# Host-packed q, k, v and spatial weight, and an unrolled local attention in groups of three units

**Profiler page.** How to read it: one execution, slowest core, us unless ns; L and a number is a source line. 1 busy time by engine, 2 the same in 40 slices (tenths; PEclk the granted TensorE clock), 3 DMA queues, 4 the chain that set the end, 5 groups by cost and what they waited for, 6 DMA issues and landing times.

```text
span 538.3 us, 9233 instructions
## 1 busy us (share of the span) xinstructions
PE 513.2 (95%) x2988; PEld 439.9 (82%) x2988; DVE 235.6 (44%) x675; ACT 189.7 (35%) x499; POOL 121.2 (23%) x176
## 2 busy tenths in 40 slices
PE   2898999999999999999999999999997999999997
PEld 1776778877789988888888888888887989899996
DVE  6589988787526422123311142111388415503240
ACT  2576787777426411011201021100343312431221
POOL 2215585232304232213100030000067000310000
DMA  5855753353024321011000000002300010010002
GB/s 113 173 126 134 187 116 83 85 120 111 2 60 128 108 76 42 29 31 30 1 0 1 0 0 0 0 0 78 89 29 1 1 60 2 0 60 0 1 19 99
DMA packets 58768, 29.52 MB, mean 55 GB/s; under 512 B 50160, under 2 KB 51696, under 8 KB 58736
## 3 DMA queue, kind: packets, MB, share of 16 engines
q1 hardware_dynamic: 57168, 28.72, 20.0%
q10 hardware_dynamic: 1568, 0.39, 0.3%
HBM read 25.95 MB, written 3.15 MB: 54 GB/s over the span
## 4 chain that ended last, share of the span: by engine, by line
PE 83%; issue 5%; DVE 5%; ACT 4%; DMA 1%; DVEq 1%; ACTq 0%; SPq 0%
PE ps L441 23%; PE ps L443 23%; PE ps L442 23%; PE ps L1228 5%; PE ps L1258 4%; PE ps L1279 3%; ACT prob L663 2%; DVE score L937 1%; PE ps L1356 1%; DMA n_words<-in_n_local 1%; DVE qT L975 1%; DVE probT L951 1%; ACT qT L686 1%; ACT probT L654 1%; DVE X L964 0%
## 5 line engine op out<-in xcount | busy, mean ns | idle before, releaser
L1147 DVE SCALAR_TENSOR_TENSOR R_l<-ps,R_h 128x512 fp32r<-128x512 f32 x36 | 24.9, 692 | 133.9 <-ACT R_h L758 133.9
L758 ACT ACTIVATE R_h<-ps 128x512 fp32r<-128x512 f32 x36 | 21.5, 596 | 132.6 <-PE ps L443 132.6
L443 PE MATMUL ps<-UT_h,wc_l 128*128 (+1 forms) x144 | 56.0, 389 | 0.0
L442 PE MATMUL ps<-UT_l,wc_h 128*128 (+1 forms) x144 | 56.0, 389 | 0.0
L441 PE MATMUL ps<-UT_h,wc_h 128*128 (+1 forms) x144 | 56.0, 389 | 0.0
L663 ACT ACTIVATE prob<-score,neg_max 128x256 f32<-128x256 f32 x96 | 47.9, 500 | 20.2 <-DVE neg_max L937 19.4
L618 POOL TENSOR_TENSOR UT_l<-xsum,UT_h 128x512 f32 (+1 forms) x12 | 16.5, 1384 | 136.2 <-ACT UT_h L749 136.2
L937 DVE CUSTOM_DVE_ANT_0 score<-ps,bias 128x256 f32<-128x256 f32 x96 | 36.8, 420 | 12.1 <-PE ps L1258 10.7
L1258 PE MATMUL ps<-kA,qT 128*128 128x128 f32 x192 | 38.3, 282 | 2.7 <-DVE kA L987 2.7
L1228 PE MATMUL ps<-ident,prob 128*128 128x128 f32 x192 | 33.3, 282 | 5.6 <-ACT prob L663 4.4
L1258 PE MATMUL ps<-kT,qT 128*128 128x128 f32 x192 | 37.9, 280 | 0.0
(11 more groups left out here) (155 smaller groups left out, 1173.8 us busy)
## 6 DMA issues: line engine op xcount, KB each, us to landing
staged<-in_moe_w_ch SPq DMA_DIRECT2D x19, 256.0 KB, 2.9
qraw<-in_q SPq DMA_DIRECT2D x16, 192.0 KB, 3.5
vB<-in_v SPq DMA_DIRECT2D x16, 192.0 KB, 2.8
out<-out_sb SPq DMA_DIRECT2D x12, 256.0 KB, 2.0
kraw<-in_k SPq DMA_DIRECT2D x14, 192.0 KB, 3.8
staged<-in_moe_w_spatial SPq DMA_DIRECT2D x6, 384.0 KB, 3.0
staged<-in_moe_w_in SPq DMA_DIRECT2D x8, 256.0 KB, 2.7
vA<-in_v SPq DMA_DIRECT2D x16, 120.0 KB, 2.6
```

Source lines behind the costliest of these rows:

```text
L442: pe.matmul(o, a[0], b[1], start=False, stop=False, skip_group_check=True)
L443: return pe.matmul(o, a[1], b[0], start=False, stop=stop, skip_group_check=True)
L758: act.activation(R[0][:, f % 3, :], ps[:, 4 + f % 4, :], ACT.Relu).then_inc(ring_hi, 1)
L1147: dve.scalar_tensor_tensor(out=R[1][:, f % 3, :], in0=ps[:, 4 + f % 4, :], scalar=0.0, in1=R[0][:, f % 3, :].bitcast(F32), op0=ALU.max, op ...
```

**Timings so far.**

| | us |
|---|---|
| median of 3 runs | 543.34 (541.08 to 543.45) |
| span of the profiled execution | 538.3 |
| PE busy | 513.2 (95%) |
| DVE, ACT, POOL busy | 235.6, 189.7, 121.2 |
| attention, first scores to last of its matmuls | 15.3 to 144 |
| first spatial matmul | 408.9 |
| data read / written | 25.95 MB / 3.15 MB |

**Reference program.**

```python
scores = scale * np.matmul(q, k.transpose(0, 1, 3, 2))          # q, k, v: (2, 8, 768, 64)
keep = is_global | is_local
scores = np.where(keep, scores + bias, -1e9)
a = softmax(scores);  attn = a @ v                              # -> x: (2, 768, 512)

h = np.maximum(xt @ w_tok1, 0.0) @ w_tok2                       # over tokens, 768 -> 256 -> 768
u = x + h.transpose(0, 2, 1)
x = u + np.maximum(u @ w_ch1, 0.0) @ w_ch2                      # 512 -> 1536 -> 512

h = np.maximum(x @ w_in, 0.0);  u, v = h[..., :512], h[..., 512:]
v_s = np.einsum('ts,bsd->btd', w_spatial, layernorm(v)) + b_spatial[None, :, None]
out = (u * v_s) @ w_out
```

**Modification.**

- The host hands over q, k, v packed: `q_pairs` (64 rows of one head, 64 of the other, by 768 queries), `k_pairs` (the same rows, and for each tile its 256 key columns ready), `v_pairs` (the values of both key blocks). A pair is three DMAs, 0.39, 0.79 and 0.79 MB, into `qT`, `kk`, `vv`. All transposes, strided copies, zeroings and `kA` for q and k are gone.
- A unit's scores are two products over 64 rows with 256 columns, each head on its half of the rows, into a bank of its own.
- The four transposed blocks of probabilities go into one bank (two banks alternate) and are copied by one instruction of 512 columns, by ACT for unit 0 of a group of three, by DVE for the others.
- Copying the output, turning it, adding the epsilon, inverting, writing X and splitting it is done once for three units.
- The attention is straight code. Pairs run sample by sample. All eight heads' biases are built at the start, six of them by POOL, which also makes the test of the counts.
- All eleven early weight pieces are issued right behind the loads of pairs 0 and 1.
- The spatial weight comes transposed in nine pieces of 512 columns, which are split like any weight (ACT high, DVE low) at new places in the order: no transposes, no PSUM.

```diff
@@ sync engine
-                def load_pair(hp, b):
-                    n = 2 * hp + b
-                    sp.wait_ge(prep_ready, 3 * n)
-                    load_raw(sp, q, qraw, hp, b)
-                    load_raw(sp, k, kraw, hp, b)
-                    sp.wait_ge(o_ready, NT * (n - 1))
-                    load_v(hp, b)
+            def load_qk(n):
+                buf, b, hp = n % 2, n // HP, n % HP
+                sp.dma_start(qT[:, buf, :], qp[b, hp, :, :]).then_inc(qk_landed[buf], 16)
+                sp.dma_start(kk[:, buf, :, :], kp[b, hp, :, :, :]).then_inc(qk_landed[buf], 16)
+
+            def load_v(n):
+                buf, b, hp = n % 2, n // HP, n % HP
+                sp.dma_start(vv[:, buf, :, :, :, :], vp[b, hp, :, :, :, :, :]).then_inc(v_landed[buf], 16)
+
+            sp.dma_start(n_words[:, :], n_both[:, :]).then_inc(n_landed, 16)
+            sp.dma_start(qT[:, 0, :], qp[0, 0, :, :]).then_inc(qk_landed[0], 16)
+            load_v(0)
+            load_qk(1)
+            load_v(1)
+            for s in range(EARLY_END):
+                load_piece(sp, s)
...
+                for n in range(2, PAIRS):
+
+                    sp.wait_ge(scores_ready, NT * (n - 1))
+                    load_qk(n)
                     sp.wait_ge(o_ready, NT * (n - 1))
+                    load_v(n)
@@ pool
+            pool.wait_ge(dist_ready, 1)
+            for h in range(2, H):
+                pool.tensor_scalar(bias[:, h, :], dist[:, :], -(2.0 ** (-8.0 * (h + 1) / H)) / SCALE, None, ALU.mult)\
+                    .then_inc(bias_ready, 1)
...
+                for G in range(GROUPS):
+                    pool.wait_ge(x_written, G + 1)
+                    split_group(G)
@@ act
+            act.dma_start(kk[:, 0, :, :], kp[0, 0, :, :, :]).then_inc(qk_landed[0], 16)
...
+            def copy_probs(g):
+                act.wait_ge(pt_ready, g + 1)
+                wait(act, o_ready, g - 1)
+                act.activation(probT[:, g % 2, :], ps[:, PT + g % 2, :], ACT.Copy).then_inc(pt_copied_act, 1)
+
+            def copy_o(G):
+                act.wait_ge(o_ready, GROUP * (G + 1))
+                wait(act, xb_ready, G)
+                act.activation(oT[:, :], ps[:, OB, 0:GROUP * P], ACT.Copy).then_inc(o_copied, 1)
...
+                for g in range(UNITS):
+                    if g + 1 < UNITS and copy_by(g + 1) == "act":
+                        copy_probs(g + 1)
+                    if g + 2 < UNITS:
+                        exps(g + 2)
+                    if g % GROUP == GROUP - 1:
+                        copy_o(g // GROUP)
@@ dve
+                for g in range(UNITS):
+                    if g + 2 < UNITS:
+                        scores(g + 2)
+                    if g + 1 < UNITS and copy_by(g + 1) == "dve":
+                        copy_probs(g + 1)
+                    G = g // GROUP
+                    if g % GROUP == 0 and G > 0:
+                        invert(G - 1)
+                    if g % GROUP == 1 and G > 0:
+                        write_x(G - 1)
+                    if g % GROUP == 2:
+                        add_eps(G)
@@ pe, scores
                 for h in range(2):
-                    for blk, keys in ((0, kA[:, par, t, :]), (1, kT[:, par, t * P:(t + 1) * P])):
-                        c = 2 * P * h + P * blk
-                        last = pe.matmul(ps[:, SC + u % 2, c:c + P], qT[:, par, h, t * P:(t + 1) * P], keys,
-                                         start=True, stop=True)
+                    rows = slice(Dh * h, Dh * (h + 1))
+                    last = pe.matmul(ps[:, SC + 2 * (g % 2) + h, 0:2 * P], qT[rows, buf, t * P:(t + 1) * P],
+                                     kk[rows, buf, t, :], start=True, stop=True)
                 last.then_inc(scores_ready, 1)
@@ pe, values
+                wait_copied(pe, g)
+                if g % GROUP == 0:
+                    wait(pe, o_copied, g // GROUP)
...
+            def turn_o(G):
+                pe.wait_ge(o_copied, G + 1)
+                wait(pe, x_written, G)
+                for i in range(GROUP):
+                    last = tr(ps[:, XB, i * P:(i + 1) * P], oT[:, i * P:(i + 1) * P])
+                last.then_inc(xb_ready, 1)
...
+                for g in range(UNITS):
+                    if g + 2 < UNITS:
+                        scores(g + 2)
+                    if g + 1 < UNITS:
+                        transpose_probs(g + 1)
+                    values(g)
+                    if g % GROUP == 1 and g > GROUP:
+                        turn_o(g // GROUP - 1)
+                turn_o(GROUPS - 1)
@@ spatial weight
-        ORDER_PE = order("w0 v0 v1 w1 v2 u0 v3 w2 v4 u1 v5 u2 u3")
-        ORDER = order("w0 v0 s0 v1 x0 s1 v2 w1 s2 x1 v3 u0 s3 v4 w2 s4 v5 u1 s5 s6 u2 x2 u3 x3")
+        ORDER_PE = order("v0 v1 v2 u0 v3 v4 u1 v5 u2 u3")
+        ORDER = order("w0 w1 v0 s0 v1 x0 s1 w2 v2 s2 w3 x1 v3 u0 s3 w4 v4 s4 v5 u1 s5 s6 u2 x2 u3 x3")
+        WSP_PARTS = [(WSP, WSP + 1), (WSP + 2,), (WSP + 3, WSP + 4), (WSP + 5, WSP + 6), (WSP + 7, WSP + 8)]
...
+            def wsp_part(i):
+
+                for s in WSP_PARTS[i]:
+                    split_lo(dve, s)
```

More of the change, by code:

```diff
@@ L361, in by @@
                 return "act", ("dve" if s % 2 else "pool")
+            if WSP <= s < WSP_END:
+                return "act", "dve"
             return "dve", "pool"
         def count(s, which, who):
-            return sum(1 for r in range(s + 1) if pieces[r] is not None and by(r)[which] == who)
+            return sum(1 for r in range(s + 1) if by(r)[which] == who)
         hi_sem = {"pool": hi_pool, "act": hi_act, "dve": hi_dve}
@@ L383, in wait_pieces @@
                 for who in table:
-                    mine = [s for s in range(first, end) if pieces[s] is not None and by(s)[which] == who]
+                    mine = [s for s in range(first, end) if by(s)[which] == who]
                     if mine:
@@ L388, in landed_count @@
         def landed_count(s):
[L390 to L394 removed]
+            return 16 * len([s] if early(s) else [r for r in range(s % SLOTS, s + 1, SLOTS) if not early(r)])
         def wait_staged(eng, s):
@@ L690, in pair @@
[L690 to L711 removed]
+                        wait(act, pt_ready, g - 1)
@@ L930, in scores @@
+            step(dve.tensor_scalar(dist[:, 0:GK], loc0[:, :], nl, None, ALU.max))
+            dve.sem_inc(dist_ready, 1)
+            step(*[dve.tensor_scalar(bias[:, h, :], dist[:, :], -(2.0 ** (-8.0 * (h + 1) / H)) / SCALE, None, ALU.mult)
+                   for h in range(2)])
+            def scores(g):
+                n, buf, t, b, hp = place(g)
+                u = g % 2
                 dve.wait_ge(scores_ready, g + 1)
                 wait(dve, probs_ready, 2 * (g - 1))
-                dve.sem_inc(dve_passed, 1)
+                if t == 0 and b == 0 and hp > 0:
+                    dve.wait_ge(bias_ready, 2 * hp)
+                at = 0 if t == 0 else P
```

675 lines of the change are left out of this document (222 added, 453 removed).

**Effect.** The kernel now needs 2.8% less time.

The changed kernel takes 527.02 us (median of four executions, 526.6 to 527.6) against 542.21 us of the kernel before beside it (540.7 to 543.5): a ratio of 0.972 [0.970, 0.975], 15.2 us or 2.8% faster. 510.5 us was forecast, with a range of 498 to 522; the sign was right, the size was half of what was expected, and the time lies outside the range. The profiled execution took 526.79 us with a span of 525.0 us, so 1.8 us lie around the span, where the sum had 5.0.

What follows compares the result with a forecast made beforehand. PE was taken to bound attention: 2.18 us a step without gaps, plus 0.46 preparing the next pair. Span 538.3 - 23.2 (steps) - 6.6 (start) - 3.0 (spatial weight) = 505.5, plus 5.0 around it: 510.5 us, range 498 to 522.

Steps and rivals of the forecast that it cites:

- latency loop: Attention: scores, eviction, exponential, transposes of the next step; a step can't be under 1.82 us, just below PE's 1.86.
- the spatial weight: Last two stages: transposes leave PE, subtractions go to DVE; gain 1.0 us ahead of first spatial matmul, 2.0 behind.
- The scores: Attention, PE's score block of a unit as two half-row products: 0.75 us, bounds 0.45 and 0.92.
- three slots of 0.22: Score block: four records, one head's second beside the other's first, take 0.66 us.
- the 0.09 for the switch of the array's mode: Score block: 0.09 us added for going from column halves to row halves to the full array.
- the third case: Score halves follow each other and each step pays a further 0.1 us for the switch: 518.5 us, chance 0.2.
- the upper end of 0.92: Score block if the heads follow each other, plus a little for a switch: 6.67 us a group, 18.7 us gained.
- The waits of 0.2 and 0.2: Attention, one step of three: PE waits for ACT's exponential, then its output copy, some 0.2 us each.
- The start: Ahead of the attention: first scores at 8.7 us instead of 15.33, gain 6.6 us, bounds 5 and 8.
- The loads: Attention: 1.97 MB a pair in 12.7 us needs 155 GB/s; costed at nothing, covered by pairs 0 and 1.
- the fourth and the fifth case: 4: forecast steps but late q, k, slow start, 516 to 523, chance 0.05; 5: loads bound attention, slower, 0.03.
- Around the span: Outside the profiled span: 5.0 us added to the forecast span of 505.5 us.

Runs made afterwards that it cites:

- Experiment 1: Changed kernel with three instead of two group buffers for the exponentials' sums, the wait for X one group looser: 510.25 us, ratio 0.941.
- experiment 2: Changed kernel with six spatial weight pieces split ahead of the first tile of v, three behind the last accumulator, none between tiles: 520.55 us, ratio 0.960.
- experiment 3: Changed kernel with both edits, three sums buffers and no spatial weight splits between the tiles of v: 505.75 us, ratio 0.932.
- experiment 5: Changed kernel with three sums buffers and moved spatial splits, second head's scores taken from the first head's 64 rows: 528.69 us, single execution.
- experiments 6 and 7: Each on three sums buffers plus moved spatial splits: 6, ACT's exponentials before its probability copy, 502.18 us; 7, all probability copies on DVE, 498.40 us.

**Why the prediction came out as it did.**

**The step that failed: which waits a group has.** The latency loop of the prediction ran from scores over eviction and exponential to the transposes, and then to the output copy and the single buffer OB. It did not ask what else an exponential waits for. The wait on `x_written` stands in both kernels one line ahead of the exponential. Before, its distance was four units; after, it is two groups, and the first unit of a group meets it at its very edge: the turn that must come before stands at the end of the same step. It makes a group 7.4 us instead of 6.37, so that the 45 steps took 110.84 us where 95.5 were forecast. Experiment 1 shows this directly, since the room for a third group and nothing else gives back 16.8 us and brings the steps to 95.04, within 0.6 of the forecast. Grouping saves instructions, but it makes a buffer's turnover three times as coarse, and two of them are then less than four single ones.

**The second failure: the spatial weight, its subtractions summed instead of placed.** A gain of 1.0 was forecast ahead of the first spatial matmul, with a bound of -1; it was a loss of 4.5. The count of the work was right (three of nine subtractions came under the last mixes, six came in the stage). But they were added up against the time at the stage's end, as if only their sum mattered. They stand between tiles in the queues of ACT and DVE, wait there for ACT's copies and then delay an eviction for which PE stands still. Their length was off as well: six of them took 2.40, 1.88 and 2.99 us in pairs, 7.3 us together, where 4.1 to 6.2 had been put. That their place outside or inside the stage decides is shown by experiment 2, in which the stage falls to 27.4 us, 2.5 below the stage before; how much of it is the order and how much the DVE work that left the stage is argued from the waits, and not shown. Behind 408.89 of before the six transposes fewer gave 0.6 rather than 2.0 us; the clock was 0.99 there, and the first matmul at 396.18 took 0.66 rather than 0.41. The records have the lower level from 392.4 to 399.2 us, so about 3.0 us of this part ran at half pace, and by an estimate from that 1.5 us were lost to it. What makes the clock fall stays open. The three idle times ahead need not be the reason: experiments 2 and 3 have the same order and the same single wait of 2.1 to 2.2 us there, and in experiment 3 the clock falls right behind it, from 374.2 to 377.6 us, while in experiment 2 it doesn't.

**The scores: right in kind, the size a little off.** 0.75 was taken and 0.64 measured, between the bounds of 0.45 and 0.92. That the two heads' blocks overlap in part is shown by experiment 5. The reading "three slots of 0.22" comes nearest to it (0.66); the 0.09 for the switch of the array's mode was not found in addition. The Trainium skill (TensorEngine Tiling (Array Packing), section Key Properties) says that a change of tiling mode drains the engine. Here three modes follow each other in every step, and the blocks of 0.64, 0.59 and 0.59 have whatever that costs in them; the expensive form of it, the third case, did not come. The transposes were 0.59 rather than 0.53 and the turn 0.48 rather than 0.39, so that PE's work in a group is 5.91 where the sum had 5.97: the errors cancel, which is luck. (At the upper end of 0.92 the prediction's own table gives 6.71 us a group and not 6.67; nothing hangs on it.)

**The waits of 0.2 and 0.2** ahead of the transposes and the values were right in kind and in their sum. They come out as 0.11 and 0.27 in experiment 1, and experiments 6 and 7 take away first one and then both: 6.29, 6.19 and 5.90 us a group.

**The start** was better than forecast: scores at 6.38 instead of 8.7, as q and k landed sooner. The 300 GB/s and the share of the queues that were assumed were too careful; the first slice of the page shows 328 GB/s. But units 0 to 2 took 4.33 us rather than 4.15, partly since PE works at half pace there until 13.8 us (score block 1.15, transposes 1.05). The prediction had the bias ready ahead of the scores, and it wasn't: PE starts them at 6.38, DVE writes the bias until 8.44 and evicts the first scores at 8.47. The time of the bias was well forecast (8.8), but the scores came 2.3 us sooner than theirs, so the bias became the limit.

**The loads** cost nothing, as forecast: no scores behind the first wait for a DMA in the attention, and the fourth and the fifth case fall away. The unrolled code cost nothing that any trace shows.

**Around the span** 1.8 us instead of 5.0. With the terms in order: 510.5 + 15.3 (steps) + 5.5 (spatial weight ahead) + 1.4 (behind) - 2.2 (start) - 0.5 (tail) - 3.2 (around) = 526.8 us.

The range was too narrow for one reason: its ends were all made from prices of known terms, and none from a wait that had been overlooked. A case of "a new wait once a group" would have had a price from the traces at hand: an exponential, a turn and an output write in a row instead of beside PE's work.

**What to carry to other kernels.**

When work is grouped, take every semaphore wait of the changed step, also those on small buffers such as sums, and write down in which step its releaser stands; a buffer for two groups is no deeper than one if the release comes at the end of the step in which it is needed. When small work is moved onto an in-order engine, ask what stands behind it and who waits for that, since its place can cost as much as its whole length although the engine has idle time (here 7.0 us for 7.3 us of work, with DVE idle for a third of the stage). And where a kernel's gain is half of what its removed work says, look at the waits of the engines beside the bounding one first: the row that named the cause was one of ACT, not of PE.

**What the runs showed of the hardware.**

- Two fp32 products over 64 rows each and 256 columns, on different halves of the rows: 0.64 us. On the same rows: 1.06 us. Cut into four of 128 columns in turn: 0.64 us.
- PE can work at its lower pace for a long time although it is never idle (156.00 of 156.00 us busy): until 32, 164 and 177 us in kernels with both heads on the same rows, until 12.9 to 15.8 us in the others. The profile's column of the granted clock reads 1.00 over these stretches because the trace has no clock record ahead of its first one; the trace of the kernel before has none at all, and its scores took 0.77 us at 15.33 and 0.39 at 19.48. One sees the lower pace only from durations (a values block of 1.05 instead of 0.59). The Trainium skill (TensorE: Matmul & The Clock Gate, Part 1) has such a slow beginning, and that it varies between runs, but as under 1% of a typical span; here the traces disagree, with up to 65.8 us between two executions of one kernel. What in these kernels keeps the pace low isn't settled.
- A subtraction of 128 x 512 with both sources in SBUF took 0.94 to 1.5 us on DVE while POOL was at work, and 1.89 for three (0.63 each) at 355.08 where it wasn't; in experiment 2 six of them took 3.69 us (0.61 each) there.
